# A fused Fourier mixing layer and rational feed-forward layer: scale coefficients made from shared products, and the second set made one slot later

## The edit

The products that don't depend on the measurement (a1, b0 and b1 times the weight's factor, a2 and a3 times its square and cube; four operations) are made once in the front, when the weight's scale is known. The factor 2^-14 of the binade goes into a new column of each batch's input scale. A set is then four operations instead of seven. In the slot of a measurement only the set of the tile with two batches is made; the set of the batch alone is made in the next slot, also behind its numerators. The copies of the matrix c5 that carry a scale (fourth measurement) follow their sets.

```diff
@@ -95,7 +95,7 @@
     return SETS.index(tuple(n for n, _, _ in tile_parts(t)))
 
 
-SET_STEPS = [6 + len(batches) for batches in SETS]
+SET_STEPS = [3 + len(batches) for batches in SETS]
 
 
 def set_done(i):
@@ -124,7 +124,7 @@
 Y_AT = [C_AT[n * K2 + K2 - 1] + 3 if n * K2 + K2 - 1 >= PRE else -2 for n in range(B)]
 W_AT = 16
 X_AT = {1: 20, 2: 33, 3: 75}
-X_STEPS = 9
+X_STEPS = 10
 BIAS_STEPS = 11
 FRONT_S1 = 2 * S1N
 FIRST_SUMS = S1N - 4
@@ -220,7 +220,7 @@
                                               (("w_top", 4), ("w_all", 1), ("w_binade", 1), ("w_rec", 1), ("w_k", 1)))
         w_scale = sb("w_scale", P, 1)
         y_top, y_binade = sb("y_top", P, B), sb("y_binade", P, B)
-        y_pair, y_rec, y_k = sb("y_pair", P, 1), sb("y_rec", P, 1), sb("y_k", P, 1)
+        y_pair, coef_w, x_unit = sb("y_pair", P, 1), sb("coef_w", P, 5), sb("x_unit", P, B)
         ident, minus_one = sb("ident", P, P), sb("minus_one", P, P, dt=F16)
         c5_scaled = several("c5_scaled", 2, ROWS, PC)
         coef = sb("coef", P, len(SETS), 6)
@@ -266,6 +266,7 @@
         k_act, k_dve = sem("k_act"), sem("k_dve")
         w_hi, w_lo = sem("w_hi"), sem("w_lo")
         s_ident, k_one, k_c5, e5r = sem("s_ident"), sem("k_one"), sem("k_c5"), sem("e5r")
+        k_cw = sem("k_cw")
         w_max, w_sum, k_w, y_sum, k_top, k_set = (sem(n) for n in ("w_max", "w_sum", "k_w", "y_sum", "k_top", "k_set"))
         f1, f2h, f2, eo = sem("f1"), sem("f2h"), sem("f2"), sem("eo")
         n_den, n_sq, n_num, n_rs, n_rec = (sem(n) for n in ("n_den", "n_sq", "n_num", "n_rs", "n_rec"))
@@ -934,6 +935,7 @@
                 dve.wait_ge(k_x, before + 4)
                 dve.tensor_scalar(x_scale[:, one], x_rec[:, one], 2.0 ** 3, None, ALU.mult).then_inc(k_x, 1)
                 dve.tensor_scalar(x_out[:, one], x_rec[:, one], 2.0 ** 3, mix_scale[:, 0:1], ALU.mult, ALU.mult).then_inc(k_x, 1)
+                dve.tensor_scalar(x_unit[:, one], x_binade[:, one], 2.0 ** -17, mix_k[:, 0:1], ALU.mult, ALU.mult).then_inc(k_x, 1)
                 dve.wait_ge(k_x, before + 7)
                 dve.tensor_scalar(x_lam[:, one], x_out[:, one], -2.0 * LAM, None, ALU.mult).then_inc(k_x, 1)
                 dve.tensor_scalar(picks[n][:, :], pick[:, :], x_out[:, one], None, ALU.mult).then_inc(k_x, 1)
@@ -974,13 +976,19 @@
                 dve.tensor_scalar(w_k[:, :], w_binade[:, :], 2.0 ** -3, None, ALU.mult).then_inc(k_w, 1)
                 dve.wait_ge(k_w, 7)
                 dve.tensor_scalar(w_scale[:, :], w_rec[:, :], 2.0 ** 3, None, ALU.mult).then_inc(k_w, 1)
+                dve.tensor_scalar(coef_w[:, 0:1], a_sb[:, 1:2], w_k[:, 0:1], None, ALU.mult).then_inc(k_cw, 1)
+                dve.tensor_scalar(coef_w[:, 1:3], b_sb[:, :], w_k[:, 0:1], None, ALU.mult).then_inc(k_cw, 1)
+                dve.tensor_scalar(coef_w[:, 3:5], a_sb[:, 2:4], w_k[:, 0:1], w_k[:, 0:1], ALU.mult, ALU.mult).then_inc(k_cw, 1)
+                dve.wait_ge(k_cw, 3)
+                dve.tensor_scalar(coef_w[:, 4:5], coef_w[:, 4:5], w_k[:, 0:1], None, ALU.mult).then_inc(k_cw, 1)
+                dve.wait_ge(k_cw, 4)
 
             def measure(n, bank):
                 dve.wait_ge(y_sum, n + 1)
                 dve.wait_ge(e4, (n + 1) * K2)
                 dve.tensor_reduce(y_top[:, n:n + 1], bank[:, D:D + K2], mybir.AxisListType.X, ALU.add).then_inc(k_top, 1)
                 dve.wait_ge(k_top, 3 * n + 1)
-                dve.tensor_scalar(y_top[:, n:n + 1], y_top[:, n:n + 1], x_inv[:, n:n + 1], 2.0 ** -90, ALU.mult, ALU.max).then_inc(k_top, 1)
+                dve.tensor_scalar(y_top[:, n:n + 1], y_top[:, n:n + 1], x_unit[:, n:n + 1], 2.0 ** -104, ALU.mult, ALU.max).then_inc(k_top, 1)
                 dve.wait_ge(k_top, 3 * n + 2)
                 dve.tensor_scalar(y_binade[:, n:n + 1].bitcast(I32), y_top[:, n:n + 1].bitcast(I32), 0x7F800000, None,
                                   ALU.bitwise_and).then_inc(k_top, 1)
@@ -993,16 +1001,12 @@
                     dve.tensor_tensor(y_pair[:, :], y_binade[:, n - 1:n], binade, ALU.max).then_inc(k_set, 1)
                     before, binade = before + 1, y_pair[:, :]
                     dve.wait_ge(k_set, before)
-                dve.reciprocal(y_rec[:, :], binade).then_inc(k_set, 1)
-                dve.tensor_scalar(y_k[:, :], binade, 2.0 ** -14, w_k[:, 0:1], ALU.mult, ALU.mult).then_inc(k_set, 1)
-                dve.wait_ge(k_set, before + 2)
-                dve.tensor_scalar(coef[:, i, 0:1], y_rec[:, :], 2.0 ** 14, None, ALU.mult).then_inc(k_set, 1)
-                dve.tensor_scalar(coef[:, i, 1:2], a_sb[:, 1:2], y_k[:, 0:1], None, ALU.mult).then_inc(k_set, 1)
-                dve.tensor_scalar(coef[:, i, 2:4], b_sb[:, :], y_k[:, 0:1], None, ALU.mult).then_inc(k_set, 1)
-                dve.tensor_scalar(coef[:, i, 4:6], a_sb[:, 2:4], y_k[:, 0:1], y_k[:, 0:1], ALU.mult, ALU.mult).then_inc(k_set, 1)
-                dve.wait_ge(k_set, before + 6)
-                dve.tensor_scalar(coef[:, i, 5:6], coef[:, i, 5:6], y_k[:, 0:1], None, ALU.mult).then_inc(k_set, 1)
-                dve.wait_ge(k_set, before + 7)
+                dve.reciprocal(coef[:, i, 0:1], binade).then_inc(k_set, 1)
+                dve.tensor_scalar(coef[:, i, 1:4], coef_w[:, 0:3], binade, None, ALU.mult).then_inc(k_set, 1)
+                dve.tensor_scalar(coef[:, i, 4:6], coef_w[:, 3:5], binade, binade, ALU.mult, ALU.mult).then_inc(k_set, 1)
+                dve.wait_ge(k_set, before + 3)
+                dve.tensor_scalar(coef[:, i, 5:6], coef[:, i, 5:6], binade, None, ALU.mult).then_inc(k_set, 1)
+                dve.wait_ge(k_set, before + 4)
 
             def weight_lo(i):
                 dve.wait_ge(w_hi, i + 1)
@@ -1089,13 +1093,13 @@
                     dve.wait_ge(n_n2, q + 1)
                     dve.scalar_tensor_tensor(out=top, in0=top, scalar=scales(q // SLOTS, 1), in1=h,
                                              op0=ALU.add, op1=ALU.mult).then_inc(n_n3, 1)
-                if q - 1 in Y_AT:
-                    n = Y_AT.index(q - 1)
-                    measure(n, d0)
-                    for i in range(len(SETS)):
-                        if SETS[i][-1] == n:
-                            coefficients(i)
-                        if SETS[i][-1] == n == B - 1:
+                for n in range(1, B):
+                    if q == Y_AT[n] + 1:
+                        measure(n, d0)
+                    if q in (Y_AT[n] + 1, Y_AT[n] + 2):
+                        i = SETS.index((n - 1, n) if q == Y_AT[n] + 1 else (n,))
+                        coefficients(i)
+                        if n == B - 1:
                             dve.wait_ge(s_ff, 16)
                             dve.tensor_scalar(c5_scaled[i - set_of(LATE_TILES[0])][:, :], c5_sb[:, :],
                                               coef[0:ROWS, i, 0:1], None, ALU.mult).then_inc(k_c5, 1)
```

## The program it belongs to

```python
X = np.fft.rfft(x, axis=1)
Yr = Xr @ w_r - Xi @ w_i + b_r
Yi = Xr @ w_i + Xi @ w_r + b_i
Yr = np.sign(Yr) * np.maximum(np.abs(Yr) - lam, 0.0)
Yi = np.sign(Yi) * np.maximum(np.abs(Yi) - lam, 0.0)
y = np.fft.irfft(Y, n=x.shape[1], axis=1)
...
h = y @ w_in
h2 = h * h
h3 = h2 * h
P = a[0] + a[1] * h + a[2] * h2 + a[3] * h3
Q = 1.0 + np.abs(b[0]) * np.abs(h) + np.abs(b[1]) * h2
g = P / (Q + 1e-06)
return (g @ w_out).astype(np.float32)
```

## Baseline

| what | value |
|---|---|
| median of 3 runs (lowest, highest) | 1447.79 us (1444.71, 1448.62) |
| profiled execution, its own time | 1446.29 us |
| its span | 1444.1 us |
| TensorE matmul (PE) busy | 1391.0 us, 96% |
| VectorE (DVE) busy | 1333.8 us, 92% |
| ScalarE (ACT) busy | 1251.6 us, 87% |
| GpSimd (POOL) busy | 632.8 us, 44% |
| chain that ended last | PE 53%, DVE 19%, ACT 16%, issue 8% |
| mean granted TensorE clock | 0.991 |

### Its profile

One profiled execution on the slowest core, in us unless ns is written; L12 is line 12 of the kernel. 1 busy time (PEld: TensorE's weight loads), 2 busy tenths in 40 slices (PEclk: granted clock), 3 DMA queues, 4 the chain that ended last, 5 costly groups with the idle time before them and its releaser, 6 DMA issues.

```text
span 1444.1 us, 21576 instructions
## 1 busy us (share of the span) xinstructions
PE 1391.0 (96%) x7498; PEld 974.2 (67%) x7498; DVE 1333.8 (92%) x1650; ACT 1251.6 (87%) x1657; POOL 632.8 (44%) x417
## 2 busy tenths in 40 slices
PE   7998999999999999999999999999999999999987
PEld 2776667677666676776767776776766666666666
DVE  5576989989999999999999999999999999999998
ACT  3577989988989889888889989988989999999986
POOL 0000544444445444444445445545445555555554
PEclk8999999999999999999999999999999999999999
DMA  8885666666456656555555555555545555555443
GB/s 260 250 266 142 146 156 138 135 140 150 102 118 154 146 112 140 128 115 122 121 108 127 121 113 118 129 111 111 114 109 108 107 94 112 117 108 110 86 97 70
DMA packets 97913, 188.07 MB, mean 130 GB/s; under 512 B 11216, under 2 KB 57744, under 8 KB 97808
## 3 DMA queue, kind: packets, MB, share of 16 engines
q0 software_dynamic: 29952, 98.58, 36.8%
q1 hardware_dynamic: 67856, 88.12, 20.7%
HBM read 50.60 MB, written 37.49 MB: 61 GB/s over the span
## 4 chain that ended last, share of the span: by engine, by line
PE 53%; DVE 19%; ACT 16%; issue 8%; DMA 2%; POOL 1%; SPq 0%; ACTq 0%; DVEq 0%; POOLq 0%
PE h_ps L552 18%; PE o_ps L582 6%; PE o_ps L567 6%; PE o_ps L569 6%; DVE den L1067 4%; DVE num L1073 4%; DVE num L1087 4%; DVE g_hi L1062 4%; PE d L529 3%; ACT num L782 3%; ACT sq L779 3%; ACT den L776 3%; ACT sq L846 3%; PE d L493 2%; PE o_ps L463 2%
## 5 line engine op out<-in xcount | busy, mean ns | idle before, releaser
L1148 POOL TENSOR_TENSOR g_lo<-num,sq 128x940 fp32r<-128x940 f32 (+1 forms) x205 | 469.5, 2290 | 99.7 <-DVE num L1073 99.5
L1140 POOL DMA_DIRECT2D den<-sq x208 | 182.8, 879 | 698.9 <-ACT sq L779 369.0
L567 PE MATMUL o_ps<-g_hi,wout_hi 128*128 128x470 f32 (+1 forms) x832 | 342.1, 412 | 0.9 <-DVE g_hi L1062 0.9
L569 PE MATMUL o_ps<-g_hi,wout_lo 128*128 128x470 f32 (+1 forms) x832 | 310.5, 374 | 0.0
L552 PE MATMUL h_ps<-yt_hi,win_hi 128*128 128x470 f16 (+1 forms) x832 | 301.9, 363 | 5.3 <-DVE num L1090 5.3
L552 PE MATMUL h_ps<-yt_hi,win_lo 128*128 128x470 f16 (+1 forms) x832 | 300.1, 361 | 0.0
L552 PE MATMUL h_ps<-yt_lo,win_hi 128*128 128x470 f16 (+1 forms) x832 | 300.1, 361 | 0.0
L1087 DVE TENSOR_TENSOR num<-h_ps,num 128x940 f32<-128x940 f32 (+1 forms) x208 | 232.1, 1116 | 33.8 <-ACT num L782 33.0
L1090 DVE SCALAR_TENSOR_TENSOR num<-num,coef,h_ps 128x940 f32<-128x940 f32 (+1 forms) x208 | 245.2, 1179 | 7.4
L1067 DVE SCALAR_TENSOR_TENSOR den<-den,g_hi 128x940 f32<-128x940 f32 (+1 forms) x208 | 244.2, 1174 | 0.1
L1062 DVE SCALAR_TENSOR_TENSOR g_hi<-num,a_sb,sq 128x940 fp32r<-128x940 f32 (+1 forms) x208 | 244.3, 1174 | 0.0
(11 more groups left out here) (161 smaller groups left out, 1581.1 us busy)
## 6 DMA issues: line engine op xcount, KB each, us to landing
den<-sq POOLq DMA_DIRECT2D x200, 470.0 KB, 4.4
spec<-s1w SPq DMA_DIRECT2D x64, 192.0 KB, 2.8
z_in<-spec SPq DMA_DIRECT2D x96, 128.0 KB, 2.6
spec<-s_out SPq DMA_DIRECT2D x96, 128.0 KB, 1.9
xw<-in_x SPq DMA_DIRECT2D x31, 384.0 KB, 4.8
out_t<-o_sb SPq DMA_DIRECT2D x25, 470.0 KB, 4.2
zp_in<-spec SPq DMA_DIRECT2D x22, 480.0 KB, 5.4
inv_in<-in_inv SPq DMA_DIRECT2D x96, 64.0 KB, 2.3
```

What stands on the lines that cost most here:

```text
L567: pe.matmul(o_ps[:, h, 0:w], wout_hi[:, f, h * P:(h + 1) * P], g_hi[q % 3][:, j, 0:w], start=f == 0, stop=False)
L569: mm = pe.matmul(o_ps[:, h, 0:w], wout_lo[:, f, h * P:(h + 1) * P], g_hi[q % 3][:, j, 0:w], start=False, stop=False)
L1148: pool.tensor_tensor(g_lo[r % 2][:, :, 0:cols(r)], ring(num, r), ring(sq, r), ALU.mult).then_inc(n_g, 1)
```

## Forecast, written ahead of the run

VectorE was taken to set the pace around each measurement. Shorter sets 2.6 us plus TensorE's gap 1.2 us less the front's 0.6 us gave 3.2 us off 1447.79 us, that is 1444.6 us, range 1440.8 to 1448.4 us.

## Timing with the edit

The edit hardly moved the run time (-0.47%).

| | before | after |
|---|---|---|
| median (lowest, highest) | 1447.36 us (1444.71, 1448.62), 4 runs | 1440.16 us (1438.41, 1441.70), 4 runs |
| profiled execution, its own time | 1446.29 us | 1441.70 us |
| its span, mean granted clock | 1444.1 us, 0.991 | 1439.8 us, 0.994 |

The ratio of the times is 0.9953, with a 95% interval from 0.9940 to 0.9966: 6.8 us faster (0.0047 x 1447.36), and between 4.9 and 8.7 us. The forecast was 3.2 us. The profiled execution of after is the slowest of its four, so the two spans show only 4.3 us.

A forecast was written before the change was run, and what follows sets the result against it.

The forecast's parts named there:

- the price of the moved set: Second set one slot after the measurement: VectorE sets the pace around each measurement; the move alone costs no wait.
- 0.87 us for each measurement: Two coefficient sets on VectorE, each 0.43 us shorter; 2.6 us over the three measurements inside the tile loop.
- 3.8: The tile loop's share: 2.6 us for shorter sets plus 1.2 us for TensorE's gap.
- The 1.2 us for TensorE's gap: TensorE's gap shrinks by more than the removed work where VectorE has slack; 1.2 us, nearly all at the fourth measurement.
- The set of four operations: Each coefficient set on VectorE takes an estimated 0.76 us instead of 1.19 us, saving 0.43 us.
- the first stop of about 1.6 us: VectorE's block behind the numerators in the measurement's slot shrinks from 3.23 to about 1.6 us.
- The front: Four more weight-scale products (about 0.8 us) and one operation per batch's scale, less 0.43 us; charged 0.6 us.
- a danger of the change: Split stop makes TensorE stumble in two slots, longer clock fall; with other costs about 1450 us; slower by over 0.3%: 0.06.

The follow-up runs named there:

- the second execution of before: The kernel before, unchanged, run once more for a second trace: 1447.22 us.
- both kernels with a spare set: Kernel after plus an unread set of four operations after each loop measurement: 1443.20 us in the measurement's slot, 1441.99 us one slot later.
- the move alone: Against the kernel before, only the second set moved one slot later, sets of seven operations kept: median 1442.96 us, ratio 0.9973.
- the operations alone: Against the kernel before, products in the front and sets of four operations, both sets still in the measurement's slot: median 1441.83 us, ratio 0.9966.

## Afterwards

### Why the prediction was wrong: the stop was priced by the work removed, not by who waited for it

The kernel took 1440.16 us against 1447.36 us, ratio 0.9953 (0.9940 to 0.9966), 6.8 us less; 1444.6 us, 3.2 us less, was forecast, with a range whose fast end was 1440.8. A distance between slots is read below between the starts of VectorE's first large operation in each.

**The main cause of the gain.** VectorE's stop in the slot of each measurement went from 3.23 to 1.61 us (at the fourth, by slots, 1.80 us less), and at the second and third measurement that was kept in full: from slot 40 to 44 the kernel takes 27.90 us instead of 29.52, from 88 to 96 51.64 instead of 53.24. TensorE waits for the last results of the slot with the stop: at the second measurement its transform step waits for the soft threshold, with a gap of 2.10 us before and 0.48 us after; at the third it waits for GpSimd's product, which waits for VectorE's remainder, with a gap of 1.58 us before and none after. The second set, moved one slot on, costs nothing there, because VectorE has waits of its own behind it, in time that TensorE and ScalarE set: at the second measurement 0.46, 0.39 and 0.40 us two and three slots on, at the third 0.34 and 0.59 us four slots on. With a set of 0.76 us added to the changed kernel, the stretch from slot 40 to 44 grew by 0.75 us when the set stood in the measurement's slot and by 0.01 us when it stood one slot later.

**The step that failed first: the price of the moved set.** The forecast took VectorE to set the pace around each measurement, so that the second set is paid wherever it stands, and booked 0.87 us for each measurement, the work removed, with 1.2 us on top, nearly all at the fourth. Measured were 1.62, 1.60 and 1.33 us, 4.55 in all, where the forecast had 3.8. With fewer operations and nothing moved, the three stretches were 2.92 us shorter, so the move brought 1.63 us: 0.77 and 0.75 us at the second and third measurement, where almost nothing was booked for it, and 0.11 us at the fourth. With the place alone changed and no operation removed, the kernel was 3.9 us faster (2.6 to 5.2), and the stretches at the second and third measurement 1.18 and 1.10 us shorter. The clue was in the trace of before: VectorE is back to back in slots 38 to 41 and waits in slots 42 to 44. The Trainium skill, page "Perfetto Trace Analysis", section "Optimizing Scalar/DVE Operations", advises breaking up the instructions of an engine that leaves bubbles on another without being saturated. The trace agrees for the second and third measurement, where the bubbles on TensorE went from 2.10 to 0.48 us and from 1.58 us to none; at the fourth VectorE is saturated and splitting brought 0.11 us.

**The 1.2 us for TensorE's gap.** The forecast did allow for more than the work removed, but put nearly all of it at the fourth measurement, where the gap looked largest (3.6 us). That is where splitting is worth least. The slots there are five large operations of VectorE end to end, 5.54 us a slot; TensorE has spare time, and its idle time there hardly fell (one gap of 3.62 us before, 1.81, 1.26 and 0.34 us after). The moved set was paid in full in its new slot (+0.94 us with its scaled copy of c5). Beyond the 0.87 us booked for the work, the fourth gave 0.46 us, and the fifth slot behind the stop, 6.18 us before and 5.68 us after, holds it. The size of an engine's gap doesn't tell what it is worth; the next wait of the other engine does.

**The set of four operations.** Estimated at 0.76 us instead of 1.19; measured 0.77. This step was right, and so was the first stop of about 1.6 us. With the operations alone changed, the stretches at the second and third measurement were 0.85 us shorter each, for 0.87 forecast.

**The front.** 0.6 us was charged, and it does not show. From the reduction of the weight's size to slot 40 the two traces of before take 310.50 us (397.48 - 86.98) and 310.45 us, after takes 310.35 us (396.09 - 85.74), and three more traces with the four products take 310.02 to 311.01 us. The four products do delay the next soft threshold by 0.79 us, and VectorE then waits less for ScalarE, so that the one after it is back in step. The charge was too large; which sign the front's share has isn't shown, since it is smaller than this scatter.

**The clock.** The forecast counted a fall of the clock only as a danger of the change and put nothing for the falls that the change would end. At the measurements the falls went with the long stop of before. At the fourth measurement the granted clock of a 10 us stretch was 0.83 and 0.66 in two executions of before and 1.00 in the five traces with a shorter stop; at the second it fell in one of the two executions, to 0.83, and cost 1.56 us there. The mean granted clock was 0.989 to 0.994 in 23 runs of before and 0.993 to 0.995 in the four of after. The seven of those 23 runs with a clock of 0.993 or more have a median of 1445.4 us, the 16 others 1447.1 us; that goes with the clock and doesn't prove it the cause. Falls elsewhere aren't ended by the change: the profiled execution of after had one (0.84 from 1000 to 1010 us) far from any measurement, behind a gap of 1.58 us, and lost 1.5 us there. The Trainium skill, page "TensorE: Matmul & The Clock Gate", section "What's actually happening", says that the clock is gated to half rate by how busy TensorE has been recently; the trace agrees in kind, with a gap of 2.08 us and matmuls of 0.59 us instead of 0.38 behind it, and a gap of nearly the same 2.10 us in another execution without a fall. What decides between the two executions isn't shown.

**What adds up and what stays open.** The loop's three stretches give 4.55 us. The time outside the span is 1.8 to 1.9 us in the runs of after and 2.2 us in the median of before, 0.3 us more. The falls of the clock in the second execution of before, against the first, make 1.56 + 0.78 = 2.34 us in one of two, an estimate of 1.2 us on average, and a loose one: it rests on two executions and leaves out the falls of the first (to 0.83 at the fourth measurement and from 140 to 150 us). Together 6.05 us, inside the interval from 4.9 to 8.7. The rest, 0.75 us, is within what the interval leaves open, and so are a share of scatter in the front and how often the clock falls. Against the forecast of 3.2 us the 3.6 us that it missed are, in the same terms, 0.75 us in the loop, 0.6 us of charge for the front, 0.3 us outside the span, 1.2 us of clock by that estimate, and 0.75 us open. So the price of the moved set was the step of the mechanism that was wrong, and it is only part of the size.

### What to carry to other kernels

Price small operations by who waits behind them and not by their sum: follow the stopped engine's queue to the late results in that slot that another engine needs, and look there for the gap, on that engine or on one that it feeds. Then look two to four slots on for the stopped engine's own waits: they are the place where moved work is free, and where there are none (slots of large operations end to end) only removing work helps. A difference of 0.1 to 2 us in a kernel of 1.4 ms is read much more surely from the distance between two marks in the traces than from medians: away from the measurements, from slot 16 on, stretches of about eight slots agree within 0.1 us in all seven traces, but for the one in after where the clock fell. Take more than one trace, since a fall of the clock moved one such distance of the same kernel by 1.55 us.

### What was not expected of the hardware

- A gap of 2.1 us on TensorE was followed by matmuls at the lower clock level in one execution (0.59 us each, granted clock 0.83 over 10 us) and by none in another of the same kernel (0.38 us, 1.00). This is one source of the spread of the kernel before, 1444.40 to 1449.44 us in 23 runs. In after, a gap of only 1.58 us was followed by matmuls of 0.59 us, the same gap in before by none.
- The time outside the span differs by kernel and hardly by run: about 2.2 us in before and in both kernels with a spare set, 1.8 to 1.9 us in after, the move alone and the operations alone. Its cause stays open.
- One execution of the kernel with the move alone took 4080.51 us, with TensorE recorded busy all the time at a granted clock of 1.00, where its other eleven took 1440.76 to 1446.76 us. It is left out of the comparison and unexplained.
